# Four bias tiles made on ScalarE, two channel-network products and one addition placed earlier in a fused attention and two-MLP kernel

### What is the reference?

```python
# attention: B, H, S, D = 4, 8, 576, 64; window 128
scores = (q @ k.T) / sqrt(D)
rel = pos[:, None] - pos[None, :]
bias = slopes[:, None, None] * (-abs(rel))          # slopes = 2 ** (-8 (h + 1) / H)
scores = where((rel >= 0) & (rel < 128), scores + bias, -1e9)
attn = exp(scores - max); attn = attn / (sum(attn) + 1e-9)
x = (attn @ v)                                      # -> (4, 576, 512)
# mixer: U (576, 32), V (32, 576), w_ch1 (512, 2048), w_ch2 (2048, 512)
h = x.transpose(0, 2, 1) @ U @ V
u = x + h.transpose(0, 2, 1)
x = u + maximum(u @ w_ch1, 0) @ w_ch2
# gated MLP: w_in (512, 1024), w_spatial (576, 576), w_out (512, 512)
h = maximum(x @ w_in, 0); u, v = halves of h
v_n = (v - mean(v)) / sqrt(var(v) + 1e-6)
out = (u * (w_spatial @ v_n + b_spatial)) @ w_out
```

### What was edited?

ScalarE makes the four 128 x 256 bias tiles of heads 4 to 7, ahead of its first exponentials. VectorE makes those of heads 0 to 3 as before; its small tail biases of pairs 2 and 3 are all made after step 1, and nothing is made after step 2. On TensorE `up(0, 1)` moves ahead of the transposes `turn(B - 1, 3, 2)` and `up(0, 2)` ahead of `turn_x(B - 1, 2)`, both from behind `mix_up(B - 2, 3)`; ScalarE's `keep_p(0, 1)` moves up with them. On VectorE `c12(0)` and `relu_b(0)` stand before `w1_slow_of(2)` instead of in the loop's first turn.

```diff
@@ scalar
+            act.wait_ge(dist_done, 1)
+            for h in range(H // 2, H):
+                act.activation(bias[:, h, :], dist[:, :], ACT.Copy,
+                               scale=-2.0 ** (-8.0 * (h + 1) / H) / SCALE).then_inc(bias_late, 1)
             step(0, 0, True)
...
             keep_pt(B - 1, 3, 2)
+            keep_p(0, 1)
             hi_xs(0, 7)
...
             w1_hi_of(1)
-            keep_p(0, 1)
             w1_shi_of(1)
@@ vector
-                    dve.tensor_scalar(bias[:, h, :], dist[:, :], -slope / SCALE, None, ALU.mult).then_inc(bias_done, 1)
+                    if i < 2:
+                        dve.tensor_scalar(bias[:, h, :], dist[:, :], -slope / SCALE, None,
+                                          ALU.mult).then_inc(bias_done, 1)
...
             for i in range(1, PAIRS):
-                dve.wait_ge(bias_done, 4 * (i + 1))
+                dve.wait_ge(bias_done, {1: 8, 2: 12, 3: 12}[i])
+                if i == 2:
+                    dve.wait_ge(bias_late, H // 2)
                 step(0, i)
-                if i + 1 < PAIRS:
-                    biases(i + 1)
+                if i == 1:
+                    biases(2)
+                    biases(3)
...
             w1_sum_of(2)
+            c12(0)
+            relu_b(0)
             w1_slow_of(2)
...
-                c12(s - 1)
+                if s > 1:
+                    c12(s - 1)
...
-                relu_b(s - 1)
+                if s > 1:
+                    relu_b(s - 1)
@@ tensor
             turn(B - 1, 3, 1, mixed)
+            up(0, 1)
             turn(B - 1, 3, 2)
             turn_back(B - 1, 2)
             turn(B - 1, 3, 3)
+            up(0, 2)
             turn_x(B - 1, 2)
...
             mix_up(B - 2, 3, pt_ps)
-            up(0, 1)
-            up(0, 2)
             turn_back(B - 1, 3)
```

More of the change, by code:

```diff
@@ L266, in program @@
         blank_set = sem("blank_set")
+        bias_late = sem("bias_late")
         bias_done = sem("bias_done")
```

### What did one profiled run look like?

The page is one execution under the profiler, slowest core; times in us unless marked ns, Lnnn a source line. Parts: engine busy times, 40 slices in busy tenths (PEclk is TensorE's granted clock), DMA queues, the critical chain, the costliest instruction groups (busy, mean ns, idle before and its releaser), DMA issues.

```text
span 719.4 us, 13038 instructions
## 1 busy us (share of the span) xinstructions
PE 708.4 (98%) x4656; PEld 663.3 (92%) x4656; DVE 452.4 (63%) x1032; ACT 339.0 (47%) x764; POOL 179.6 (25%) x184
## 2 busy tenths in 40 slices
PE   8999999999999999999999999999999999999998
PEld 5677777799999999999999999999898998998997
DVE  6978787788673265248878976976384454354341
ACT  6878788865352243334444444444352432432422
POOL 2598646510009806660050000000010100100100
PEclk9999999999999999999999999999999999999999
DMA  7669974055457855899286175468900100100101
GB/s 224 192 212 389 355 262 144 16 177 189 176 171 260 300 205 181 285 370 374 87 277 220 44 264 176 149 208 301 335 1 1 67 0 0 66 0 0 66 1 67
DMA packets 72145, 122.46 MB, mean 170 GB/s; under 512 B 4896, under 2 KB 43808, under 8 KB 71584
## 3 DMA queue, kind: packets, MB, share of 16 engines
q1 hardware_dynamic: 72096, 121.82, 49.0%
HBM read 74.29 MB, written 47.51 MB: 169 GB/s over the span
## 4 chain that ended last, share of the span: by engine, by line
PE 74%; DVE 4%; ACT 0%; issue 0%; DVEq 0%
PE bank L1916 8%; PE bank L1918 8%; PE bank L1917 8%; PE bank L1958 4%; PE bank L1960 4%; PE bank L1959 4%; PE wide L1958 3%; PE wide L1960 3%; PE wide L1959 3%; PE bank L2067 2%; PE bank L2069 2%; PE bank L2068 2%; PE bank L1883 2%; PE bank L1881 2%; PE bank L1882 2%; PE wide L1882 2%
## 5 line engine op out<-in xcount | busy, mean ns | idle before, releaser
L1916 PE MATMUL bank<-xs,w1s 128*128 128x384 f32 x336 | 113.0, 336 | 1.0 <-DVE tok L1440 0.8
L1918 PE MATMUL bank<-xs,w1s 128*128 128x384 f32 x336 | 112.3, 334 | 0.0
L1917 PE MATMUL bank<-xs,w1s 128*128 128x384 f32 x336 | 112.3, 334 | 0.0
L1073 ACT ACTIVATE rk<-tok 128x768 fp32r<-128x768 f32 x72 | 61.0, 849 | 71.1 <-PE bank L1960 32.4
L914 POOL TENSOR_TENSOR vl<-vr,vh 128x512 fp32r<-128x512 f32 x8 | 11.2, 1405 | 291.8 <-ACT vh L1198 291.8
L1051 ACT ACTIVATE sums_u<-bank 128x384 f32<-128x384 f32 x72 | 35.3, 491 | 89.8 <-PE bank L1918 89.5
L927 ACT ACTIVATE sc<-sc,mn 128x256 f32<-128x256 f32 (+1 forms) x144 | 67.0, 468 | 19.7 <-DVE mn L1258 19.7
L1958 PE MATMUL bank<-rk,w2q 128*128 128x384 f32 x208 | 69.9, 336 | 0.2 <-DVE rk L1462 0.2
L1959 PE MATMUL bank<-rk,w2q 128*128 128x384 f32 x208 | 69.5, 334 | 0.0
L1960 PE MATMUL bank<-rk,w2q 128*128 128x384 f32 x208 | 69.5, 334 | 0.0
L1916 PEld LDWEIGHTS bank<-xs,w1s 128*128 128x128 f32 x336 | 63.1, 188 | 2.7 <-issue 1.3
(11 more groups left out here) (216 smaller groups left out, 1839.3 us busy)
## 6 DMA issues: line engine op xcount, KB each, us to landing
r_scr<-tok SPq DMA_DIRECT2D x20, 768.0 KB, 3.8
tok<-r_scr SPq DMA_DIRECT2D x15, 768.0 KB, 6.8
w1raw<-w SPq DMA_DIRECT2D x32, 256.0 KB, 4.1
w2q<-w_scr SPq DMA_DIRECT2D x4, 2048.0 KB, 10.3
wc_scr<-wprep SPq DMA_DIRECT2D x12, 512.0 KB, 6.5
w_scr<-tok SPq DMA_DIRECT2D x11, 512.0 KB, 3.1
qkraw<-qk SPq DMA_DIRECT2D x16, 320.0 KB, 4.9
qkraw<-qk SPq DMA_DIRECT2D x16, 288.0 KB, 3.5
```

Of the source, the lines that this page charges most:

```text
L1073: act.activation(rk[:, n % RING, 0], raw(g, RAW_OF[m])[:, 2 * j:2 * j + 2, :], ACT.Relu if m <= 3 else ACT.Copy).then_inc(rk_hi, 1)
L1916: pe.matmul(o, wh, ah, start=(k == 0 and m in FRESH), stop=False, skip_group_check=True)
L1917: pe.matmul(o, wl, ah, start=False, stop=False, skip_group_check=True)
L1918: last = pe.matmul(o, wh, al, start=False, stop=(k == 1), skip_group_check=True)
```

### What were the times without the change?

| | before |
|---|---|
| time, median of 3 | 721.33 us |
| profiled execution | 721.14 us, span 719.4 us |
| TensorE matmul busy | 708.4 us (98%) |
| VectorE busy | 452.4 us (63%) |
| ScalarE busy | 339.0 us (47%) |
| GpSimd busy | 179.6 us (25%) |

### What was predicted before the run?

The prediction took TensorE, busy 98% of the span, to bound the kernel, so only its waits could be won: 1.45 + 0.81 - 0.4 = 1.9 us, and 721.33 - 1.9 = 719.4 us, range 718.2 to 720.6.

### Faster or slower?

New time over old: 0.9972, so close to no change.

The kernel after takes 719.14 us (median of 8 runs, 718.35 to 719.74), beside 721.25 us for the kernel before on the same chips. The ratio is 0.9972, with a 95% interval of 0.9961 to 0.9983: 2.0 us less, between 1.2 and 2.8. The profiled execution took 719.51 us with a span of 717.7 us.

A forecast was written before the change was run, and what follows sets the result against it.

The forecast's parts named there:

- the start: TensorE's 1.45 us wait for VectorE's copy of the transposes, behind pair 3's biases: all of it should go.
- ScalarE's four tiles: At the start, ScalarE's four bias tiles fall into its idle time before the first exponentials and cost nothing.
- the attention has no later wait that gives this back: After the start, TensorE has no wait in the attention until the last pair, so the 1.45 us stay won.
- The step for the last pair: Two moved products fill 1.03 us idle, delay VectorE's chain about 0.6 us; 1.03 us given back, some 0.4 us lost.
- The step for the addition c12(0): In unit 1, TensorE's 0.81 us wait for c12(0) goes, as the addition fits VectorE's idle 1.13 us before 154.63.

### Why was the prediction nearly right in its sum and off in two of its three steps?

- The forecast was 719.4 us and 719.14 was measured. The main cause of the gain is the start: with the edit of the biases alone (four tiles on ScalarE, the small tail biases made after step 1, products and addition as before) the kernel took 719.23 us (ratio 0.9970), the whole of the gain. VectorE had spent 2.74 us, from 24.21 us on, on the biases of the fourth pair of heads (pair 3) before it copied the transposes, and TensorE had waited 1.45 us for that copy. Without them the copy starts at 24.73 instead of 26.95 us, and TensorE stands 1.5 us earlier (26.29 instead of 27.79 us). The forecast's term for this was 1.45 us, and 1.51 us were measured. ScalarE's four tiles cost nothing, as forecast: its first exponential starts at 7.20 us with and without them.
- Why the wait was there at all was only half seen. The four instructions are slow by their place. At 24 us GpSimd was summing weights, and three of the four took 0.74 to 0.84 us each. Made by VectorE at 17 us, while GpSimd was idle, all four took 0.98 us, and that move alone brought 0.9 us (720.42 us), with a new wait of 0.53 us for the copy at 19.17 us. It kept 0.69 of the 1.51 us at the start; the rest needs the work to leave VectorE.
- The step "the attention has no later wait that gives this back" mostly held: that stretch took 108.55 us against 108.57. But a load of q and k now comes 0.24 us late near 50 us, in a stretch where the transfers fill the DMA engines. In the profiles of the four other kernels with an earlier start it was 0.24, 0.53, 0.78 and 1.35 us late, and in the three with the old start it was not late. So a single execution can give back that much.
- The step for the last pair had the right mechanism and the wrong sign. I said that the two moved products fill 1.03 us of idle time, delay what stands behind by about 1.0 us, and end with a loss of 0.4 us, since VectorE's chain of additions, low parts and normalisation has a pause of only 0.40 us. The chain did hold: TensorE waits 0.62 us for a low part at `up(0, 5)`. The mis-sized terms are the idle time and, with it, the delay. From the first transposes of the last pair to the products with v, TensorE took 5.62 instead of 5.07 us, so the delay was 0.55 us and not 1.0: the 2.08 us of work (12 matmuls of 0.174 us) filled 1.53 us, 0.50 more than the two waits that the view lists. VectorE's additions came 0.55 us later, and its pause took up most of that: the normalisation (145.40 us after, 146.84 us before) came only 0.08 us later, counted from the last pair's first transposes, and not 0.6. Of the 1.53 us filled, 1.36 were given back up to `mix_down`, close to the 1.4 that the forecast gives back, and 0.17 us were won instead of 0.4 lost. With the products moved alone that gain was taken back at the wait for the addition c12, which grew from 0.81 to 1.02 us, and the time was unchanged (721.37 us, ratio 1.0).
- The step for the addition c12(0) was wrong. I took TensorE's wait of 0.81 us for it as the last limit there and forecast that all of it is won. The wait went, and the product behind it waited 1.01 us for a sum kept by ScalarE. ScalarE's copy stands behind the rounding of unit 3's weights, and that behind VectorE's sums of them; in the kernel before the copy ended at 159.74 us, 0.20 us before TensorE used it at 159.94, so little over 0.2 us could be won at all. With c12 moved alone that stretch was 0.24 us shorter and the time 721.07 us (ratio 0.9995). With all three edits it was no shorter, 10.88 us against 10.87, since TensorE arrives 0.2 us earlier at a chain that doesn't move with it (ScalarE's rounding starts 21.94 us after the last pair's first transposes before, and 22.00 us after). With the kept sum put before that rounding the wait went, 0.75 us came back as a wait for the addition c22(1), and the stretch took 10.60 us.
- That the sum is so close is in part luck, since the two misses partly cancel: +0.57 us from the last pair (0.17 won instead of 0.4 lost) and -0.82 us from c12. By the profiled executions the terms come to 1.5 + 0.2 + 0.0 = 1.7 us, as the spans do (719.4 and 717.7); the timed medians say 2.1, with an interval that holds both.

### What carries over to other kernels?

A listed wait can be the last of several that end close together. Before pricing its removal, find when the next product's own inputs are ready: an input that is ready 0.20 us before use caps the gain at about 0.2 us, whatever the wait's length. A small instruction on a side engine is priced by where it stands: look at what the engine next to it does in the same microsecond, and price another place and another engine apart (here 0.69 and 1.51 us). When two edits aim at one chain, measure them alone: here the 0.15 us that the moved products won alone came back as 0.21 us more wait at the next limit.

### What did the runs show of the hardware?

- VectorE's and GpSimd's instructions stretch each other when they run at the same time, and either may lose. VectorE's 128x256 bias took 0.28 us alone and 0.84 us at 25.30 us beside GpSimd; a 128x512 subtraction took 0.67 or 2.06 us; GpSimd's 128x640 subtraction took 1.55 us as a rule and 3.52 us when VectorE was busy with the weights. Which of two loses is not told by the printed starts: with GpSimd about 0.2 us ahead both outcomes occurred. ScalarE's four bias tiles took 1.33 us in all, while GpSimd was making the tail's distances beside them.
- Two pauses of TensorE that the timeline prints as 0.44 and 0.59 us took in 1.53 us of matmuls. By starts they were larger: where nothing is awaited, the next work starts 0.85 us after the eight transposes and 0.36 us after the later four (kernel after), and in the kernel before it started 1.53 and 1.19 us after them, which leaves 0.68 and 0.83 us. The printed ends overlap the next work, so the pauses look smaller than what they can hold.
- A load can come late though nothing of it was changed. With 322 GB/s in the stretch from 44 to 53 us and the DMA engines at 97.9%, the kernel before got its q and k in time; the kernel after issues that load 1.72 us earlier (43.65 instead of 45.37 us), would use it 1.76 us earlier (50.03 instead of 51.79 us), and waits 0.24 us. Why it lands late then was not settled.
